# Squares moved to ScalarE, xr of batch 0 built in place of u and earlier, VectorE's sums first, high parts of w_v made by ScalarE

**Profile.** One profiled execution on the slowest core, in us unless ns is written; L12 is line 12 of the kernel. 1 busy time (PEld: TensorE's weight loads), 2 busy tenths in 40 slices (PEclk: granted clock), 3 DMA queues, 4 the chain that ended last, 5 costly groups with the idle time before them and its releaser, 6 DMA issues.

```text
span 508.4 us, 7788 instructions
## 1 busy us (share of the span) xinstructions
PE 466.3 (92%) x2848; PEld 415.3 (82%) x2848; DVE 354.1 (70%) x732; ACT 228.9 (45%) x473; POOL 220.9 (43%) x213
## 2 busy tenths in 40 slices
PE   5789889999999999999999999697898759989997
PEld 4677778889999999999998998586787648878885
DVE  6589996496766565567676863876987993699503
ACT  6699996464333333334433343161264542552120
POOL 6647765422534566433564346516245290063000
PEclk9899999999999999999999999998989959999999
DMA  6999944311121121221212212112020312210003
GB/s 183 244 227 224 197 94 81 111 41 43 42 85 58 67 84 41 84 79 46 85 44 81 63 62 83 43 43 77 8 82 1 124 41 104 104 43 0 2 0 124
DMA packets 45441, 41.20 MB, mean 81 GB/s; under 512 B 20832, under 2 KB 36704, under 8 KB 45408
## 3 DMA queue, kind: packets, MB, share of 16 engines
q1 hardware_dynamic: 45408, 40.78, 29.5%
HBM read 37.62 MB, written 3.15 MB: 80 GB/s over the span
## 4 chain that ended last, share of the span: by engine, by line
PE 69%; DVE 15%; ACT 7%; issue 5%; DMA 2%; POOL 2%; SPq 0%; ACTq 0%; DVEq 0%; POOLq 0%
PE bank L1311 16%; PE bank L1312 15%; PE bank L1313 15%; PE bank L1448 12%; PE bank L1449 6%; ACT e_sb L638 3%; DVE rL L1187 2%; DMA v<-in_v_dram 2%; DVE xrL L1082 2%; DVE c L1181 2%; DVE w1L L1003 2%; ACT qbd L618 1%; PE bank L1291 1%; DVE c L1177 1%; PE bank L1363 1%
## 5 line engine op out<-in xcount | busy, mean ns | idle before, releaser
L1311 PE MATMUL bank<-ucH,w1H 128*128 128x384 f32 x280 | 96.1, 343 | 13.7 <-DVE c L1177 8.5
L1313 PE MATMUL bank<-ucH,w1L 128*128 128x384 f32 x280 | 95.0, 339 | 0.0
L1312 PE MATMUL bank<-ucL,w1H 128*128 128x384 f32 x280 | 94.9, 339 | 0.0
L568 POOL TENSOR_TENSOR w1S<-stg 128x256 f32<-128x256 f32 x20 | 19.8, 991 | 168.9 <-PE bank L1313 168.9
L1311 PEld LDWEIGHTS bank<-ucH,w1H 128*128 128x128 f32 x280 | 53.2, 190 | 22.6 <-issue 15.6
L582 POOL TENSOR_TENSOR w2L<-stg,w2H 128x512 fp32r<-128x512 f32 x40 | 60.2, 1526 | 1.6
L1312 PEld LDWEIGHTS bank<-ucL,w1H 128*128 128x128 f32 x280 | 53.6, 191 | 2.0
L1313 PEld LDWEIGHTS bank<-ucH,w1L 128*128 128x128 f32 x280 | 53.3, 190 | 0.0
L774 ACT ACTIVATE rH<-c 128x384 fp32r<-128x384 f32 x36 | 18.9, 526 | 68.4 <-DVE c L1115 68.4
L809 ACT ACTIVATE rH<-c 128x384 fp32r<-128x384 f32 x24 | 12.6, 525 | 61.2 <-DVE c L1181 61.2
L1312 PE MATMUL bank<-w2L,rH 128*128 128x512 f32 x96 | 38.8, 404 | 0.0
(11 more groups left out here) (142 smaller groups left out, 1187.5 us busy)
## 6 DMA issues: line engine op xcount, KB each, us to landing
stg<-in_moe_w_ch_dram SPq DMA_DIRECT2D x24, 512.0 KB, 3.5
stg<-in_moe_w_k_dram SPq DMA_DIRECT2D x8, 512.0 KB, 3.5
stg<-in_moe_w_v_dram SPq DMA_DIRECT2D x8, 512.0 KB, 3.4
vw<-in_v_dram SPq DMA_DIRECT2D x16, 240.0 KB, 5.6
kn<-in_k_dram SPq DMA_DIRECT2D x8, 384.0 KB, 5.6
qn<-in_q_dram SPq DMA_DIRECT2D x8, 384.0 KB, 6.7
v<-in_v_dram SPq DMA_DIRECT2D x8, 384.0 KB, 5.6
stg<-in_moe_w_tok_dram SPq DMA_DIRECT2D x6, 256.0 KB, 3.9
```

Of the source, the lines that this page charges most:

```text
L568: pool.tensor_tensor(s1, a21, a22, ALU.add).then_inc(w1s_done, 1)
L1311: pe.matmul(dst, wH, mH, start=start, stop=False, **more)
L1312: pe.matmul(dst, wH, mL, start=False, stop=False, **more)
L1313: return pe.matmul(dst, wL, mH, start=False, stop=stop, **more)
```

**Starting point.**

- median of 3 runs: 509.79 us
- the profiled execution's own time: 510.17 us
- its span in the trace: 508.4 us
- TensorE matmul busy: 466.3 us (92%)
- VectorE busy: 354.1 us (70%)
- ScalarE busy: 228.9 us (45%)
- GpSimd busy: 220.9 us (43%)
- chain that ended last, by engine: PE 69%, DVE 15%, ACT 7%, issue 5%
- TensorE, VectorE busy in 100 to 220 us: 119.5 and 78.2 us
- TensorE, VectorE busy in 340 to 360 us: 16.9 and 14.0 us
- TensorE, VectorE busy in 400 to 420 us: 10.7 and 19.3 us, mean granted clock 0.74

**Computes.**

```python
def _moe_ref(x, w_tok1, w_tok2, w_ch1, w_ch2):            # w_ch1 512x1536, w_ch2 1536x512
    xt = x.transpose(0, 2, 1)
    h = np.maximum(xt @ w_tok1, 0.0) @ w_tok2
    u = x + h.transpose(0, 2, 1)
    h2 = np.maximum(u @ w_ch1, 0.0) @ w_ch2
    return u + h2

def _moe2_ref(x, mu_k, mu_r, w_k, w_v, w_r):              # w_k 512x1024, w_v 1024x512, w_r 512x512
    x_prev = np.concatenate([zeros, x[:, :-1, :]], axis=1)
    xk = mu_k * x + (1.0 - mu_k) * x_prev
    xr = mu_r * x + (1.0 - mu_r) * x_prev
    k = np.maximum(xk @ w_k, 0.0)
    v = k * k @ w_v
    r = 1.0 / (1.0 + np.exp(-(xr @ w_r)))
    return r * v
```

**Patch.**

- The squares of steps 12 to 19: VectorE's max-and-multiply (and its multiply for `kr`) becomes a Relu and a Square on ScalarE, with the high part behind them on the same engine.
- VectorE's order in these steps: the sums of P4 and P3 each stand ahead of the low part that stood before them, and the last low part is made after place 3.
- `xr` of batch 0 is mixed in steps 8 to 11, and in place of `u` of batch 0 (with two `sg` tiles for the part that ScalarE makes); its first four tiles are split one or two at a time in step 16. `xr` of batch 1 is mixed and split one tile at a time in steps 17 to 19.
- Two of the mixings for `xk` of batch 1 go to place 3 of step 13, and the splits of its operands are spread differently over steps 14 and 15.
- The high part of `w_v` (steps 12 to 19) is made by ScalarE; GpSimd makes the low part only.

Beside what is shown, the diff only declares the semaphores `wv_high` and `relu_done`.

```diff
@@ -312,13 +312,17 @@
                 (10, 1): (0, 1), (10, 2): (3,), (11, 1): (4, 5), (11, 2): (6, 2),
-                (14, 3): (0, 1), (15, 1): (3, 4), (15, 2): (5, 6), (15, 3): (2,)}
+                (14, 3): (0,), (15, 1): (1, 3), (15, 2): (4, 5), (15, 3): (6, 2)}
         MIX_AT = {(7, 1): ((0, 0), (1, 0)), (7, 2): ((2, 0), (3, 0)), (8, 1): ((0, 1), (1, 1)), (8, 2): ((2, 1), (3, 1)),
-                  (13, 1): ((0, 0), (1, 0), (2, 0), (3, 0)), (13, 2): ((0, 1), (1, 1), (2, 1), (3, 1))}
-        XR_AT = {(16, 1): (0, 1), (16, 2): (2, 3), (17, 1): (0, 1), (17, 2): (2, 3), (18, 1): (4, 5), (18, 2): (6, 7)}
-        XR_HIGH_AT = {(16, 2): (0, 1), (16, 3): (2, 3), (17, 2): (0, 1), (17, 3): (2, 3), (18, 2): (4, 5), (18, 3): (6, 7)}
-        XR_LOW_AT = {(16, 3): (0, 1, 2, 3), (17, 3): (0, 1, 2, 3), (18, 3): (4, 5, 6, 7)}
+                  (13, 1): ((0, 0), (1, 0), (2, 0)), (13, 2): ((3, 0), (0, 1), (1, 1)), (13, 3): ((2, 1), (3, 1))}
+
+        XR_ORDER = (4, 5, 6, 7, 0, 1, 2, 3)
+        XR_AT = {(8, 1): (4,), (8, 2): (5,), (9, 1): (6,), (9, 2): (7,), (10, 1): (0,), (10, 2): (1,), (11, 1): (2,),
+                 (11, 2): (3,), (17, 1): (0,), (17, 2): (1,), (17, 3): (2,), (18, 1): (3,), (18, 2): (4,), (18, 3): (5,),
+                 (19, 1): (6,), (19, 2): (7,)}
+        XR_SPLIT_AT = {(16, 1): (0,), (16, 2): (1, 2), (16, 3): (3,), (17, 2): (0,), (17, 3): (1,), (18, 1): (2,),
+                       (18, 2): (3,), (18, 3): (4,), (19, 1): (5,), (19, 2): (6,), (19, 3): (7,)}
@@ -575,8 +579,11 @@
                 pool.wait_ge(ld_w[2], landed_piece("w2", n))
-                pool.tensor_copy(hi, stg[2][:, :]).then_inc(wb_high, 1)
-                pool.wait_ge(wb_high, n + 1)
+                if n < NQ:
+                    pool.tensor_copy(hi, stg[2][:, :]).then_inc(wb_high, 1)
+                    pool.wait_ge(wb_high, n + 1)
+                else:
+                    pool.wait_ge(wv_high, n - NQ + 1)
                 for half in range(2):
@@ -719,6 +726,11 @@
+            def high_wv(n):
+                act.wait_ge(ld_w[2], landed_piece("w2", n))
+                wait_second(act, n - 2)
+                act.activation(w2H[n % 2][:, :], stg[2][:, :], ACT.Copy).then_inc(wv_high, 1)
+
@@ -748,13 +760,21 @@
                 kk, half = n % KT, n // KT
-                act.activation(xrF[:, kk, half * GR:half * GR + GR], u_tile(kk, 2 * b + half, 1), ACT.Copy,
+                if b == 0:
+                    i = XR_ORDER.index(n)
+                    if i >= 2:
+                        act.wait_ge(xr_mixed, i - 1)
+                    dst = sg[i % 2][:, 0:GR]
+                else:
+                    dst = xrF[:, kk, half * GR:half * GR + GR]
+                act.activation(dst, u_tile(kk, 2 * b + half, 1), ACT.Copy,
                                scale=omu[:, 1, kk:kk + 1]).then_inc(tr_mixed, 1)
...
                 kk, half = n % KT, n // KT
-                act.wait_ge(xr_mixed, 8 * b + n + 1)
-                act.activation(xrH[:, kk, half * GR:half * GR + GR], xrF[:, kk, half * GR:half * GR + GR],
+                part = slice(half * GR, half * GR + GR)
+                act.wait_ge(xr_mixed, 8 if b == 0 else 8 + n + 1)
+                act.activation(xrH[:, kk, part], u_tile(kk, half) if b == 0 else xrF[:, kk, part],
                                ACT.Copy).then_inc(xrh_done, 1)
@@ -764,7 +784,7 @@
                     mix_r(q // 17, n)
-                for n in XR_HIGH_AT.get((q, place), ()):
+                for n in XR_SPLIT_AT.get((q, place), ()):
                     high_xr(q // 17, n)
@@ -804,9 +824,16 @@
-                def high_k(n, f, half, src):
+                def high_k(n, f, half, c):
                     act.wait_ge(sq_done, 4 * k + n)
-                    act.activation(rH[slot][:, f, half * GR:half * GR + GR], src[:, :], ACT.Copy).then_inc(rh_done, 1)
+                    act.activation(rH[slot][:, f, half * GR:half * GR + GR], c[:, :], ACT.Copy).then_inc(rh_done, 1)
+
+                def power(n, c):
+
+                    act.wait_ge(sum_done, 5 * q + n + 1)
+                    act.activation(c[:, :], c[:, :], ACT.Relu).then_inc(relu_done, 1)
+                    act.wait_ge(relu_done, 3 * k + n - 1)
+                    act.activation(c[:, :], c[:, :], ACT.Square).then_inc(sq_done, 1)
@@ -816,17 +843,26 @@
                 act.activation(kr[:, :], bank[0][:, 0:GR], ACT.Relu).then_inc(kr_done, 1)
+                wait_second(act, q - 2)
+                act.wait_ge(kr_done, k + 1)
+                act.activation(kr[:, :], kr[:, :], ACT.Square).then_inc(sq_done, 1)
+                high_k(R11, 0, 0, kr)
                 if q < NA - 1:
                     high_w1(q + 1)
-                wait_second(act, q - 2)
-                high_k(R11, 0, 0, kr)
                 ahead(q, 2)
+                power(R22, c22)
                 high_k(R22, 1, 1, c22)
...
                     high_wr(1)
+                else:
+                    high_wv(q)
+                power(R21, c21)
                 high_k(R21, 1, 0, c21)
+                power(R12, c12)
                 high_k(R12, 0, 1, c12)
                 ahead(q, 3)
+                if q == 16:
+                    high_wv(q)
@@ -849,8 +885,6 @@
                 if q == NQ + NKP:
-                    for n in range(KT, 2 * KT):
-                        mix_r(0, n)
                     for n in range(KT, 2 * KT):
@@ -1070,17 +1104,23 @@
                 kk, half = n % KT, n // KT
-                dst = xrF[:, kk, half * GR:half * GR + GR]
-                dve.wait_ge(tr_mixed, 8 * b + n + 1)
-                dve.scalar_tensor_tensor(out=dst, in0=u_tile(kk, 2 * b + half), scalar=mu[:, 1, kk:kk + 1], in1=dst,
+                x = u_tile(kk, 2 * b + half)
+                if b == 0:
+                    i = XR_ORDER.index(n)
+                    dst, part = x, sg[i % 2][:, 0:GR]
+                else:
+                    i, dst = n, xrF[:, kk, half * GR:half * GR + GR]
+                    part = dst
+                dve.wait_ge(tr_mixed, 8 * b + i + 1)
+                dve.scalar_tensor_tensor(out=dst, in0=x, scalar=mu[:, 1, kk:kk + 1], in1=part,
                                          op0=ALU.mult, op1=ALU.add).then_inc(xr_mixed, 1)
...
                 dve.wait_ge(xrh_done, 8 * b + n + 1)
-                dve.tensor_tensor(xrL[:, kk, part], xrF[:, kk, part], xrH[:, kk, part].bitcast(F32),
-                                  ALU.subtract).then_inc(xrl_done, 1)
+                dve.tensor_tensor(xrL[:, kk, part], u_tile(kk, half) if b == 0 else xrF[:, kk, part],
+                                  xrH[:, kk, part].bitcast(F32), ALU.subtract).then_inc(xrl_done, 1)
@@ -1091,7 +1131,7 @@
                     mix_r(q // 17, n)
-                for n in XR_LOW_AT.get((q, place), ()):
+                for n in XR_SPLIT_AT.get((q, place), ()):
                     low_xr(q // 17, n)
@@ -1176,11 +1216,6 @@
-                def square(n, c):
-                    dve.wait_ge(sum_done, 5 * q + n + 1)
-                    dve.scalar_tensor_tensor(out=c[:, :], in0=c[:, :], scalar=0.0, in1=c[:, :], op0=ALU.max,
-                                             op1=ALU.mult).then_inc(sq_done, 1)
-
@@ -1190,38 +1225,33 @@
                 plus(P6, u2, Bk, p1)
-                dve.wait_ge(kr_done, k + 1)
-                dve.tensor_tensor(kr[:, :], kr[:, :], kr[:, :], ALU.mult).then_inc(sq_done, 1)
                 ahead(q, 1)
...
                 plus(P7, u3, Bk, p1)
-                low_k(R11, 0, 0, kr)
                 if q < NA - 1:
                     low_w1(q + 1, 0)
+                low_k(R11, 0, 0, kr)
                 dve.wait_ge(sum_done, 5 * q + 2)
...
                 plus(P5, c22, A, u3)
-                square(R22, c22)
                 ahead(q, 2)
...
                     wide(1, 1)
+                plus(P4, c21, Bk, p1)
                 low_k(R22, 1, 1, c22)
-                plus(P4, c21, Bk, p1)
-                square(R21, c21)
                 if q < NA - 1:
                     low_w1(q + 1, 1)
-                low_k(R21, 1, 0, c21)
                 if q == NQ:
...
                 plus(P3, c12, A, u2)
-                square(R12, c12)
-                low_k(R12, 0, 1, c12)
+                low_k(R21, 1, 0, c21)
                 if q == NQ:
...
                 ahead(q, 3)
+                low_k(R12, 0, 1, c12)
```

More of the change, by code:

```diff
@@ L213, in build_program @@
         w1s_done, w1h_done, w1_split = sem("w1s_done"), sem("w1h_done"), sem("w1_split")
-        wb_high, wb_split = sem("wb_high"), sem("wb_split")
+        wb_high, wv_high, wb_split = sem("wb_high"), sem("wv_high"), sem("wb_split")
         last_high, last_split = sem("last_high"), sem("last_split")
@@ L222, in build_program @@
         xrh_done, xrl_done = sem("xrh_done"), sem("xrl_done")
-        kr_done, sq_done, v_done, tile_done = sem("kr_done"), sem("sq_done"), sem("v_done"), sem("tile_done")
```

(1 more changed line is left out.)

**Predicted.** TensorE sets the pace but stops for VectorE in steps 12 to 18: 20.4 us of pauses and 5.7 us of low clock, a ceiling of about 26 us. Less 6 us given back, 20 us gained: 490 us, range 484 to 499.

**Effect.** The kernel now needs 3.5% less time.

The kernel after takes 491.41 us (median of 4 runs, 490.81 to 492.0) against 509.49 us before (4 runs, 508.15 to 510.85): a ratio of 0.9645, 95% interval 0.9616 to 0.9675, so 18.1 us less. The span of the profiled execution fell from 508.4 to 489.3 us. In the kernel after TensorE's lines are L1339 to L1341 and L1476, VectorE's sums L1155 (steps 0 to 11) and L1217 (12 to 19), its low parts L1222, the low part of `xr` L1122, ScalarE's Relu L834 and Square L836.

A forecast was written before the change was run, and what follows sets the result against it.

The forecast's parts named there:

- Pauses of 20.4 us could go: TensorE's stops for VectorE in steps 12 to 18: 9.3 us before the gate, 8.5 and 2.6 us in other pauses.
- Two to three us off VectorE's chain in each step, by squares and by order: Squares leave VectorE and low parts go behind the sums releasing TensorE: 2 to 3 us a step, three pauses nearly gone.
- 1.5 to 2 us of the gate's pause stay, behind ScalarE's relu, square and high part: Before the gate some 8 us go; ScalarE's longer chain then comes last, so 1.5 to 2 us of pause stay.
- 5.7 us of low clock, 1 to 2 stay: Slow TensorE matmuls behind long pauses: 2.1 us at the gate, 1.2 us behind each of three others; 1 to 2 us stay.
- Mixing xr in steps 8 to 11 costs up to 1 us: Mixing xr there loads VectorE where TensorE is almost never idle, giving back up to 1 us.
- ScalarE delays TensorE by some 3 us in each of eight steps: Slower case: ScalarE waits for w_v's load or its longer chain; steps 8 to 11 lose 1 us each; about 515 us, slower 0.03.

**Why the prediction was right.**

The prediction was 490 us (484 to 499) with a 0.93 chance of faster; measured were 491.41 us against 509.49. **The main cause: VectorE's chain set TensorE's pauses in steps 12 to 16, and the change took the squares off it and put the low parts behind the sums.** With nothing undone but the move of the squares the kernel took 516.0 us (ratio 1.0130), and with nothing undone but the order 499.8 us; with the move of `xr` undone it took 495.38 us. Of the 24.6 us by which the squares' return made it slower than the change, 11.6 came through GpSimd: its low part of `w_v` starts behind ScalarE's high part, which then comes late. With the high part of `w_v` on GpSimd in both, squares on VectorE or on ScalarE are 504.42 against 487.92 us.

- *Pauses of 20.4 us could go.* TensorE's waits for VectorE behind step 11 fell from 9.3, 8.5 and 2.6 us to 2.0, 0.9 and 1.3: 16.2 us gained. The prediction left 3.5 to 4 us of the 20.4 and so had 16.4 to 16.9. Right in place and in size: by TensorE's matmuls steps 12 to 15 became 12.5 us shorter, the step with the gate 7.7 us.
- *Two to three us off VectorE's chain in each step, by squares and by order.* Right in sum, but the two were not priced apart. On the kernel before, the squares' move alone gave 8.6 us (501.49 us): VectorE, which works in order, then waited 24.4 us for ScalarE's high parts ahead of its next sums, against 5.9 us before. With all of the change but the order that wait was 22.6 us, with the order 0.2 us. The order, with the spread and an earlier high part of `kr`, gave 3.0 us while VectorE kept the squares (507.42 against 504.42 us), and 8.4 us with them gone: each makes the other pay.
- *1.5 to 2 us of the gate's pause stay, behind ScalarE's relu, square and high part.* Right: 2.03 us, and the chain ahead of the gate runs over these three on ScalarE.
- *5.7 us of low clock, 1 to 2 stay.* Right in kind, undersized. Summed from the starts of the matmuls, an estimate, the lower clock cost some 7 us before: 1.5 to 1.7 behind each of the three pauses and 2.2 at the gate (granted clock 0.74 in 400 to 420 us). After, behind the pause of 2.03 us, it was 0.66 in 395 to 400 us, and three matmuls in a row took 1.28 us in place of 0.68 until 399.8 us: about 1.6 us stay. In steps 13 to 16 no such stretch is left.
- *Mixing xr in steps 8 to 11 costs up to 1 us.* Undersized: ScalarE's Relu of `kr` in step 12 came 2.2 us later (315.86 us after the start in place of 313.70). With the mixings behind the last sum of each step it was back at 313.64 us, and the kernel took 488.93 us.
- *ScalarE delays TensorE by some 3 us in each of eight steps* was the way to the slower side. The way exists, through GpSimd, which the sum left out: its low part of `w_v` now starts only when ScalarE has made the high part. TensorE lost 0.35 to 0.45 us by it in each of steps 13, 14, 15, 17 and 18, 1.9 us in all. With the high part of `w_v` back on GpSimd the kernel took 487.92 us, 3.5 us less than with the whole change. Of this difference the other 1.6 us are, in the profiled executions, TensorE's clock at the gate: behind pauses of 2.03 us in both kernels twelve matmuls took 4.42 us in the one and 2.81 us in the other.

The time came out 1.4 us above the forecast, and errors offset each other in the sum. Between the two profiled executions (19.1 us) the pauses for VectorE gave 16.2 us, much as forecast. The clock gave some 5.4 us where the sum had 3.7 to 4.7, and a pause of 1.3 us in step 15 went that the sum did not have. Against that stand 2.2 us for `xr` where it had up to 1, and the 1.9 us for `w_v` that it put at nothing. That the forecast came so near is in part luck. The spread of the mixings and splits over steps 13 to 15 made no difference (491.68 us with it undone).

One thing stays open: why the clock fell behind a pause of 2.03 us in one kernel and not in the other, and so how much of the 3.5 us is the price of that part of the change. Two other executions of the kernel after had a mean granted clock of 1.00 and still took 490.81 and 492.0 us.

**What to carry to other kernels.**

Before work goes from a full engine to an idle one, read which operation ends the wait and put that first in the engine's order: an engine in order that gives away work and then waits for its result ahead of a sum gains only a part (the squares' move gave 8.6 us alone, and 16.5 us with the order and `xr` already in place). Ask of each part which third engine, buffer or load starts behind it; here the high part of `w_v` on ScalarE held back GpSimd, and TensorE's weight loads waited for it. Not every wait made so costs time: ScalarE's own 2.1 us for the load of `w_r`, held up by the same staging buffer, delayed TensorE by 0.2 us at most. A mark set by a helping engine can move without the critical engine; check it against the critical engine's own instructions. Preparations belong behind the last operation that the critical engine waits for in a step, even where the busy share looks low.

**What the runs showed of the hardware.**

VectorE's operations with two inputs in SBUF, the on-chip memory, got slower beside GpSimd's, up to the whole length of GpSimd's instruction. From the kernel after, two timelines:

```profile
383.34 2.41 POOL L594 TENSOR_TENSOR WrL<-stg,WrH 128x1024 fp32r<-128x1024 f32 x1 [0.38 <-ACT WrH L736]
...
383.70 2.46 DVE L1122 TENSOR_TENSOR xrL<-u,xrH 128x384 fp32r<-128x384 f32 x1 [0.88 <-ACT xrH L777]
```

VectorE's 0.5 us of work ended at 386.16, 0.41 us behind GpSimd's end at 385.75: by these times it stood still until GpSimd was through. In the kernel before a square of 2.37 us (0.56 us undisturbed) ended 0.42 us behind a GpSimd operation of 2.40 us in the same way. The sums, with one operand from a PSUM bank, took 0.54 to 0.56 us on average in every kernel. The Trainium skill, page "SBUF — State Buffer", section "SBUF: two separate sides", states that VectorE and GpSimd share a port pair as an exclusive lock, held for the whole instruction, and that VectorE needs it when it has two SBUF inputs and the GpSimd operation reads SBUF too. These rows agree. So the place of GpSimd's work in time is part of VectorE's chain: with ScalarE's high part of `w_v` 3.3 us behind the mark of step 14 instead of 6.4 us, and 6.5 us earlier in step 12, the same work made the kernel 3.4 us slower (1.25 us of it in step 14, 2.6 us in step 12).

After pauses of 2.0 to 2.2 us ahead of the gate TensorE's clock fell in three kernels and stayed in three others. Behind 2.03 us (the kernel after), 2.18 us (GpSimd's low part cut to a quarter) and 2.02 us (without the spread) a row of gate matmuls took up to 0.63 us each. Behind 2.03 us (`w_v`'s high part on GpSimd), 2.23 us (mixings at place 3) and 2.03 us (`w_v`'s high part earlier on ScalarE) they took 0.39 to 0.40 us from the second on. The length of the pause does not sort these six; what does is not shown. Such a drop cost about 1.6 us, as much as many a change that one wants to measure.
